# Attention values in two blocks of three key tiles, and a subtraction moved from GpSimd to VectorE

## The edit

- `pv` is issued for three key tiles at a time: tiles 3 to 5 of the head before behind slot 0, and tiles 0 to 2 behind slot 3. `denominators` goes from slot 2 into the block of slot 3, `turn_m` from slot 4 to the end of that block. `cluster` of the next pair goes from slot 5 of an even head to the front of the block behind slot 0 of an odd head.
- The first two `maxima` of head h+2 are both issued between the two halves of slot 5's scores; before, the first stood in front of both.
- VectorE computes the subtraction of the pair's first head (`rest_of_heads`, behind the fifth maximum of an even head); GpSimd keeps that of the second.
- ScalarE's roundings of a pair's heads stand in slots 0 and 3 of the even head, with the first at the end of the odd head before and the last at slot 0 of the odd head behind.
- The normalising for the first dense group goes from the end of head 14 into head 15.

```diff
# GpSimd
-                if h % 2 == 0 and pairs and h >= -2:
+                if h == -2:
                     rest(G, 0)
# ScalarE
-                        for n in {0: (0,), 1: (1, 2), 2: (3,), 3: (4,), 5: (5,)}.get(kt, ()):
+                        for n in {0: (1, 2), 3: (3, 4)}.get(kt, ()):
                             round_heads(G, n)
-                    if kt == 4 and live(h + 1):
+                    if h % 2 and 1 <= (h + 3) // 2 < NPAIR and kt == 5:
+                        round_heads((h + 3) // 2, 0)
+                    if h % 2 and 1 <= (h + 1) // 2 < NPAIR and kt == 0:
+                        round_heads((h + 1) // 2, 5)
+                    if h == 14 and kt == 3:
+                        root(0)
+                    if kt == 3 and live(h + 1):
                         copy_m(h + 1)
...
-                    if h == 15 and kt < 2:
-                        round_x(0, 2 * kt)
-                        round_x(0, 2 * kt + 1)
+                    if h == 15 and kt in (2, 3):
+                        round_x(0, 2 * kt - 4)
+                        round_x(0, 2 * kt - 3)
# VectorE
+            def rest_of_heads(G):
+                dve.wait_ge(rounded, N_RND * G + 1)
+                dve.wait_ge(placed2[(G - 1) % 2], ((G - 1) // 2 + 1) * N_P2)
+                d.tensor_tensor(lo[:, 0, :], raw[G % 2][:, 0, :], q2[G % 2][:, 0, :].bitcast(F32),
+                                ALU.subtract).then_inc(lowered, 1)
...
                 if h == BH - 1:
+                    dve.wait_ge(rr_wide, 1)
+                    dve.wait_ge(par_in, 3 * DMA)
+                    for c in range(DT):
+                        normalise(0, c, psum[:, 7, :])
                     add_last(1)
...
                     if rows and w == 4:
                         turn_rows(GR)
+                    if rows and w == 4:
+                        rest_of_heads(GR)
# TensorE, in slot(h, kt)
-                    elif h % 2 == 0 and (h + 4) // 2 < NPAIR:
-                        cluster((h + 4) // 2)
-                    if h == -2:
+                    elif h == -2:
+                        cluster(1)
                         for n in range(17):
                             keep_running(G_TOK)
-                    if h == 14:
-                        pe.wait_ge(rden_set, 4 * 13 + 1)
-                        widen_rr(0, 7)
-                    if live(h + 2):
-                        maxima(h + 2, 0)
...
                 if kt == 5 and live(h + 2):
+                    maxima(h + 2, 0)
                     maxima(h + 2, 1)
...
-                if kt == 4 and live(h + 1):
-                    turn_m(h + 1)
+
                 if kt == 0 and live(h - 1):
-                    pv(h - 1, 4)
-                    pv(h - 1, 5)
-                if kt in (2, 4) and live(h):
-                    pv(h, kt - 2)
-                    pv(h, kt - 1)
-                if kt == 2 and live(h - 1):
-                    denominators(h - 1)
+                    if h % 2 and (h + 3) // 2 < NPAIR:
+                        cluster((h + 3) // 2)
+                    for j in range(3, KT):
+                        pv(h - 1, j)
+                    if h == BH - 1:
+                        pe.wait_ge(rden_set, 4 * 13 + 1)
+                        widen_rr(0, 7)
+                if kt == 3 and live(h):
+                    if live(h - 1):
+                        denominators(h - 1)
                     if h == 14:
                         sum_squares(0, 7, G_TOK - 4)
+                    for j in range(3):
+                        pv(h, j)
+                if kt == 3 and live(h + 1):
+                    turn_m(h + 1)
```

More of the change, by code:

```diff
@@ L566, in rest @@
                     pool.wait_ge(first_dve, F_BELOW_FIRST[1])
-                if i == 0 and G > 0:
+                if G > 0:
                     pool.wait_ge(placed2[(G - 1) % 2], ((G - 1) // 2 + 1) * N_P2)
@@ L777, in _ @@
                             square(0, 3)
-                    if h == 14 and kt == 3:
-                        root(0)
-                    if h == 15 and kt < 2:
-                        round_x(0, 2 * kt)
-                        round_x(0, 2 * kt + 1)
+                    if h == 15 and kt in (2, 3):
+                        round_x(0, 2 * kt - 4)
+                        round_x(0, 2 * kt - 3)
                     if h == BH - 1 and kt in (1, 3):
@@ L1207, in _ @@
                         turn_rows(GR)
+                    if rows and w == 4:
+                        rest_of_heads(GR)
                     if odd and GO > 1 and w == 4:
                         cluster_max(GO)
-                    if h == 14 and w == 10:
-                        mean_squares(0, psum[:, 7, G_TOK - 4:G_TOK])
                 if live(h + 1):
                     join_max(h + 1)
+                if h == 14:
+                    mean_squares(0, psum[:, 7, G_TOK - 4:G_TOK])
                 if odd:
                     first_max(GO)
-                if h == 14:
-                    reciprocal_rms(0)
                 if live(h - 1):
@@ L1220, in _ @@
                 if h == 14:
[L1221 to L1224, removed]
+                    reciprocal_rms(0)
                 if live(h + 2):
@@ L1754, in _ @@
                     slot(h, kt)
-            for kt in range(4, KT):
+            for kt in range(3, KT):
                 pv(BH - 1, kt)
```

## The computation

```python
# q, k, v: (2, 8, 768, 64), centroids: (8, 16, 64)
mask = argmax(q_n . c_n) == argmax(k_n . c_n)            # by query and key
scores = where(mask, (q @ k.T) / sqrt(64), -1e9)
attn = softmax(scores)
x = attn @ v                                             # 16 heads in all
x = rms_norm(x) ; x = (silu(x @ w_gate) * (x @ w_val)) @ w_out
out = (s * relu(x @ w_in) ** 2 + b) @ w_out2
```

## Baseline

| what | value |
|---|---|
| time, median of 3 (lowest to highest) | 777.51 us (776.78 to 777.88) |
| the profiled execution: its own time, its span | 777.14 us, 775.5 us |
| TensorE matmul busy, share of the span | 757.7 us, 98% |
| TensorE busy in 40 to 220 us, of 180.0 | 178.49 us |
| VectorE busy in 40 to 220 us | 133.95 us |
| GpSimd busy in 40 to 220 us | 166.43 us |
| TensorE idle in front of the maxima matmuls, all ended by the DMA into k or others | 2.5 us |
| mean of one maximum taken (L1059), x192 | 557 ns |
| mean of one subtraction of a head on GpSimd (L569), x16 | 1834 ns |
| granted TensorE clock, mean | 0.999 |

### Its profile

How to read it: one execution, slowest core, us unless ns; L and a number is a source line. 1 busy time by engine, 2 the same in 40 slices (tenths; PEclk the granted TensorE clock), 3 DMA queues, 4 the chain that set the end, 5 groups by cost and what they waited for, 6 DMA issues and landing times. The chain is left out here.

```text
span 775.5 us, 10947 instructions
## 1 busy us (share of the span) xinstructions
PE 757.7 (98%) x3677; PEld 584.7 (75%) x3677; DVE 587.0 (76%) x920; ACT 381.0 (49%) x626; POOL 206.0 (27%) x151
## 2 busy tenths in 40 slices
PE   6999999999999999999999999999999999999997
PEld 4666666666657888888878788888888878888875
DVE  5677777777677555567889999999878898787643
ACT  5666776677583222344344434333255453453543
POOL 4599999999971000100000000000000000000000
PEclk9999999999999999999999999999999999999999
DMA  4434534442405232133223212212133112201242
GB/s 154 117 97 119 125 90 131 121 108 68 145 11 175 89 103 86 56 112 104 81 82 131 75 54 82 63 60 82 41 85 120 54 55 70 81 31 51 82 149 96
DMA packets 35921, 70.48 MB, mean 91 GB/s; under 512 B 6120, under 2 KB 10216, under 8 KB 35872
## 3 DMA queue, kind: packets, MB, share of 16 engines
q1 hardware_dynamic: 35248, 69.05, 29.1%
q10 hardware_dynamic: 624, 0.82, 0.3%
HBM read 52.50 MB, written 3.15 MB: 72 GB/s over the span
## 5 line engine op out<-in xcount | busy, mean ns | idle before, releaser
L1059 DVE TENSOR_REDUCE m_half<-psum 128x1 f32<-128x384 f32 x192 | 104.6, 557 | 50.8 <-PE psum L1619 50.2
L581 POOL TENSOR_TENSOR arena<-arena 128x768 f32<-128x768 f32 x75 | 137.3, 1831 | 19.0 <-ACT arena L660 14.7
L660 ACT ACTIVATE arena<-psum 128x384 f32<-128x384 f32 x192 | 87.4, 485 | 57.6 <-PE psum L1596 55.2
L1619 PE MATMUL psum<-k,q 80*128 80x384 f32 x192 | 72.1, 376 | 2.5 <-DMA k<-k 1.8
L1629 PE MATMUL psum<-arena,vv 128*64 128x384 f32 x384 | 72.6, 499 | 0.0
L1593 PE MATMUL psum<-q,k 81*128 81x384 f32 x192 | 66.0, 344 | 0.3 <-DMA q<-q 0.3
L1596 PE MATMUL psum<-q,k 128*128 128x384 f32 x192 | 65.1, 339 | 0.1
L1619 PEld LDWEIGHTS psum<-k,q 80*128 80x128 f32 x192 | 35.9, 187 | 34.6 <-issue 22.9
L1346 DVE TENSOR_TENSOR spare<-spare,psum 128x512 f32<-128x512 f32 (+1 forms) x63 | 51.0, 810 | 10.4 <-PE psum L1792 9.4
L1285 DVE TENSOR_TENSOR k<-raw_all,q 128x512 fp32r<-128x512 f32 x56 | 38.5, 688 | 26.4 <-ACT q L835 26.1
L835 ACT ACTIVATE q<-raw_all 128x512 fp32r<-128x512 f32 x56 | 35.0, 626 | 37.2 <-PE psum L1817 17.9
(11 more groups left out here) (277 smaller groups left out, 1863.3 us busy)
## 6 DMA issues: line engine op xcount, KB each, us to landing
raw_all<-w_dram SPq DMA_DIRECT2D x120, 256.0 KB, 2.6
raw_all<-qk_dram SPq DMA_DIRECT2D x8, 768.0 KB, 4.8
raw_all<-w_dram SPq DMA_DIRECT2D x12, 512.0 KB, 3.7
spare<-w_dram SPq DMA_DIRECT2D x20, 256.0 KB, 2.9
vv<-v_dram SPq DMA_DIRECT2D x8, 384.0 KB, 3.4
q<-lo SPq DMA_DIRECT2D x8, 384.0 KB
x_t<-misc SPq DMA_DIRECT2D x32, 96.0 KB, 2.2
k<-lo SPq DMA_DIRECT2D x8, 378.0 KB
```

Of the source, the lines that this page charges most:

```text
L581: g.tensor_tensor(acc[h % 2][:], first[:], p_of(h, i)[:], ALU.add).then_inc(added, 1)
L660: s.activation(p_of(h, kt)[:, HALF * e:HALF * e + HALF], psum[:, n % NS, 0:HALF], ACT.Exp, scale=SCALE).then_inc(exped, 1)
L1059: d.tensor_reduce(m_half[:, w // 2, w % 2:w % 2 + 1], ps_max[w % NM], AX.X, ALU.max).then_inc(max_taken, 1)
L1619: t.matmul(ps_max[w % NM], q1[p][0:KM, i, P * j:P * j + P], k1[p][0:KM, i, HALF * f:HALF * f + HALF], start=True, stop=True).then_inc(max_ ...
```

## On the chip

The edit cost 1.7% of the run time.

The changed kernel takes 789.85 us (median of 4 runs, 787.87 to 790.71) against 777.14 us before (775.95 to 777.88): ratio 1.0171, 95% interval 1.0149 to 1.0193. It is slower by 12.7 us. Slower was the forecast, but by 3.5 us, and the time lies above the range.

What follows compares the result with a forecast made beforehand. The prediction took TensorE to bound the stage, with VectorE's pace deciding whether gains could be had. Its terms, -4.5 + 8.5 + 2 - 2.5 = +3.5 us, gave 781 us, range 772 to 787.

Steps and rivals of the forecast that it cites:

- the term for the paired maxima: Slots 2 to 3 and slot 5: TensorE waits for VectorE about 0.3 us twice, 0.55 us a head, 8.5 us in all.
- One value block a head goes: Value blocks on TensorE: one fewer a head saves 0.28 us each, 4.5 us over 16 heads.
- The cluster work saves nothing by its move to another block: Cluster work on TensorE: it stood beside a block already, so moving it saves nothing.
- The moved subtraction costs 0.3 us in seven heads: Subtraction on VectorE behind the fifth maximum: mostly hidden by the value block behind slot 0, 0.3 us left, 2 us in all.
- GpSimd's relief pays nothing: GpSimd loses the moved subtraction: no gain, since TensorE never waits for GpSimd.
- The waits for the DMA into k may go: Idle time before the maxima: earlier key roundings may remove some of 2.5 us, entered as minus 2.5 us.
- The late normalising is neutral: Normalising moved later, into head 15: claimed neutral.

Runs made afterwards that it cites:

- the kernel with both ends of the stage put back: Changed kernel with subtraction on GpSimd, maxima pulled apart, normalising for the first dense group moved back, two more fillers before the first scores: 789.43 us.
- all three cuts on the changed order: Changed kernel with subtraction on GpSimd, half of each maximum, and half of the small placing DMAs from the third pair on: 782.05 us.
- both edits: Changed kernel with the first head's subtraction back on GpSimd and the side-by-side maxima pulled apart: 787.32 us, ratio 1.0148.

## Afterwards

### Why the time came out as it did

**The main cause.** TensorE waits in the runs of score and maxima matmuls. The change takes one value block out of every head and so makes four long runs of a pair of heads out of six short ones, with the same 72 matmuls; at the same time it puts two maxima matmuls side by side twice in a head, puts a subtraction between VectorE's maxima, and puts the turning of the maxima row behind a value block instead of in front of it. Measured for one pair: the blocks went from 11.63 to 11.13 us, the runs from 14.03 to 15.90 us, the pair from 25.66 to 27.03 us. From the turning for head 1 to that for head 15 this is 8.6 us of the 12.6 us that stood at the first dense matmul.

Nothing in these runs leaves much room. TensorE issues one maximum and two score matmuls in 0.53 us; VectorE takes 0.55 us for the maximum; ScalarE took 1.68 to 1.84 us for four exponentials in a row, one for each two score matmuls, and has other work between. PSUM lets VectorE be two maxima late and ScalarE three halves of scores. A value block uses none of these banks, so there they can catch up.

Where the 1.87 us of a pair are, by edits that took one thing back and by the length of the runs:

| part | us a pair | shown by |
|---|---|---|
| side-by-side maxima in the two runs of 19 | 0.70 | pulled apart, a run fell from 4.00 to 3.65 us |
| the subtraction on VectorE, one run of 19 | 0.33 | given back to GpSimd, the run fell from 4.33 to 4.00 us |
| the rest, for the most part in the two runs of 17 | 0.84 | 3.78 us in every kernel with whole maxima where no DMA was late, 3.55 us with half of each maximum |

In a run of 17 the wait of 0.44 us for VectorE behind two maxima side by side turns, when they are pulled apart, into one of 0.34 us for ScalarE's copy of the maxima row, which stands behind the turning. Before the change a value block lay between the turning and the next maximum. A kernel with the turning alone put back was not run, so its share is argued. A long run is not slow by its length: without the first two parts 19 matmuls took 3.65 us, 0.192 us each, and the runs of 13 before the change took 2.56 us, 0.197 us each.

Taking the waits away did not bring the time back, because others took their place. Above the kernel before, in the same round, stood: 12.7 us for the change, 13.5 us with the subtraction given back, 12.3 us with the maxima apart, 11.6 us with both, 10.2 us with both and half of the small placing DMAs left out. With both, a pair took 26.01 us where nothing else was late; in the others TensorE came to the next pair's first maximum before the DMAs had placed its keys (6.6 us of waits), and when these were made short it waited for ScalarE, which waits for GpSimd's cluster work. With the subtraction on GpSimd, half of every maximum and half of the placing left out, the changed order took 782.05 us and the order before, with the last two of these cuts, 772.82 us. Of these 9.2 us, 3.9 stand in one pair with a wait for the DMA into k that the cuts left and a half clock behind it; in a later pair the difference is 0.73 us, about half of the 1.37 us of the whole kernels.

The other parts, from the two traces: +2.6 us up to the turning for head 1, +1.4 us behind that for head 15, and within the 8.6 us about 0.9 us in the pair in which ScalarE also squares for the dense layers.

**The step that failed** is the size of the term for the paired maxima, 0.55 us a head where 0.77 us were measured without the subtraction, 3.1 us too little over the 14 heads between the turnings; and the start and the end of the stage were put at nothing, where 4.0 us were lost. With the 0.9 us for the squares these are 8 of the 9.2 us between the forecast of +3.5 us and the measured +12.7 us.

Point by point:

- *Slower, because two maxima matmuls side by side make TensorE wait for VectorE, 0.55 us a head*: right in direction and mechanism, and the step that failed in size. With the subtraction taken off, as the forecast priced it by itself, the runs of a pair took 15.57 against 14.03 us: 0.77 us a head. A wait costs its own length and about 0.10 us more, because the first matmul behind it lets the next begin after 0.28 us instead of 0.18 (112.00 to 112.28 us). The turning now stands behind the block, so the first maximum of the next head comes near the end of ScalarE's copy of the row. And only VectorE was thought of, where the DMAs, ScalarE and GpSimd are late in turn.
- *One value block a head goes, worth 0.28 us, 4.5 us in all*: right. Measured 0.50 us a pair, 0.25 us a head.
- *The cluster work saves nothing by its move to another block*: right for TensorE, but the move brings its followers on GpSimd and ScalarE into a run without a block. With the subtraction given back, the maxima apart and the placing short this cost 0.58 us in that run (4.23 us, against 3.65 us in the head without the cluster work).
- *The moved subtraction costs 0.3 us in seven heads*: right in size, in five of them. Given back, the run fell there from 4.33 to 4.00 us; in head 10 ScalarE held the run up either way, and in head 0 a wait of 0.99 us stood behind the subtraction. *GpSimd's relief pays nothing*: right, with the subtraction given back the kernel took 789.20 us, 789.85 us with the change whole.
- *The waits for the DMA into k may go, 2.5 us, by earlier roundings of the keys*: the number was near, the reason not. 3.1 us of idle weight loads became 0.3 us, and the first and the last pair gained about 1.9 us by it. But TensorE came later: with the subtraction given back and the maxima apart the waits came back as 6.6 us.
- *The late normalising is neutral*: right for the move itself. Put back, the stretch from the last turning to the dense layers took 17.7 us, as without. But this stretch is 1.4 us longer than before. In the trace of the changed kernel ScalarE first waits for the turning and copies the row, and only then loads its table for the exponentials, while TensorE is in a run; before the change it loaded the table before that copy, at 217.32 us. No run has put this back.

```profile
227.47 0.80 ACT L681 ACTIVATE q<-psum 1x768 fp32r<-1x768 f32 x1 [2.13 <-PE psum L1670]
228.29 1.28 ACT L661 ACT_TABLE_LOAD   x1
229.59 2.52 ACT L661 ACTIVATE arena<-psum 128x384 f32<-128x384 f32 x6
230.13 0.44 PE L1607 MATMUL psum<-q,k 81*128 81x384 f32 x1 [1.59 <-ACT arena L661]
...
237.36 0.44 PE L1607 MATMUL psum<-q,k 81*128 81x384 f32 x1 [0.70 <-ACT arena L661]
```

- *Not thought of: the start.* In head 0 TensorE waits 0.99 us for VectorE, and from 32 us on the granted clock is 0.50. By windows of the changed kernel (the window, its length, then busy us of TensorE, its weight loads, VectorE, ScalarE and GpSimd, the granted clock, DMA share, GB/s):

```profile
28.00:30.00 2.00, 1.01 (x7) 0.58 (x5) 2.00 (x5) 1.80 (x4) 0.10 (x1) 1.00 0.00 0
30.00:32.00 2.00, 1.91 (x9) 1.57 (x10) 1.93 (x4) 0.98 (x2) 1.81 (x2) 1.00 0.19 44
32.00:34.00 2.00, 2.00 (x8) 1.38 (x8) 1.38 (x4) 0.84 (x2) 1.75 (x1) 0.50 0.19 41
34.00:36.00 2.00, 2.00 (x10) 0.76 (x8) 0.00 (x0) 1.72 (x3) 0.91 (x1) 0.65 0.54 119
```

The value block in that stretch took 2.98 us (33.55 to 36.53) where the others take 2.09 us. In the profiled execution before the change the same windows show 1.00 throughout. The fall is not bound to the changed order, though: in that of the order before with half of each maximum the window from 28 us has 0.50 as well:

```profile
28.00:30.00 2.00, 2.00 (x8) 2.00 (x7) 1.00 (x4) 1.05 (x3) 0.02 (x1) 0.50 0.05 12
```

What stays open: how what is left of the loss of a pair divides among the three score banks, the two maxima banks and the place of the turning. A third maxima bank or a fourth score bank was not tried; all eight banks are in use. Neither the order before with nothing but two value blocks nor the changed order with the turning in front of a block was run, so what the merging of the blocks costs by itself is not shown.

### What to carry to other kernels

A block of TensorE's work that fills none of the banks the other engines empty is not only cost: it is where they can catch up, and where a result can travel from one engine to the next unseen. Before merging such blocks, lay each engine's work in the longest run between two blocks beside TensorE's time for it, count how many results the banks between them hold, and look at what stood in front of a block and will now stand behind it. Here the other engines were nearly as slow as TensorE: taking away the wait that the profile named gave room to the next one, so price a change by the whole head and not by the wait it removes, and price the two ends of the stage by themselves.

### What the runs showed of the hardware

- The granted clock fell from 1.00 to 0.50 (2.4 to 1.2 GHz) after waits that were short: behind one of 0.99 us in the changed kernel's first head, behind one of 0.7 us in front of the first scores with the subtraction back on GpSimd, where it stayed at 0.50 from about 28 to 37 us, and behind 1.9 us at 92 us in the kernel with both ends of the stage put back. The Trainium skill, page "TensorE: Matmul & The Clock Gate", section "What's actually happening", says that an idle TensorE is put back to half its clock; the trace agrees in that idle time came first each time. The price can be as large as the wait: a value block took 2.98 us at the half clock and 2.09 us at the full one. The length of the wait alone does not decide it: in front of the first scores, kernels that waited 0.65 us (half of each maximum, changed order) and 0.71 us (all three cuts on the changed order) kept the full clock, and others that waited 0.66 us (both edits) and 0.72 us (maxima apart) lost it.
- TensorE's pace changed at the edge of every value block: the next load stood 0.60 us idle for nothing that the profile names, and a block cost a fixed 0.16 us beside its passes, for two tiles and for three. The Trainium skill, page "TensorEngine Tiling (Array Packing)", section "Key Properties", says that changing the tiling mode drains the engine; the idle load and the fixed cost would fit that, but no run changes the mode alone.
- The same subtraction of 128x768 took VectorE 0.92 us at 28.55 us, with GpSimd idle. In the six other heads GpSimd was in the middle of an addition, and the subtraction ended 0.81 to 0.82 us after that addition every time: 1.88 us at 109.60 us (the addition ended at 110.66 us), 1.27 us at 164.50 us (it ended at 164.95 us). As these rows read, it waited for GpSimd's instruction to end, so its price depends on where it meets one.
